# Attention scores in a fused attention and two-layer kernel: eight 64-row matmuls per step in place of four block-diagonal ones

## The chip, the cores and the metric

The kernel runs as one program on one NeuronCore of a Trainium2 chip. Its five engines each follow their own list of instructions and meet at semaphores: TensorE (PE in the profile; its weight loads are shown apart as PEld), VectorE (DVE), ScalarE (ACT), GpSimd (POOL) and SyncE (SP), which here only starts transfers. The metric is the device time of one execution in microseconds (us). Three executions of the kernel before took 1605.18, 1602.66 and 1603.51 us, a median of 1603.51.

## The reference

Attention over pooled keys and values, then two feed-forward blocks, all in float32. What matters of it:

```
B, H, S, D = 8, 8, 576, 64          # batch, heads, queries, head width
k_p = k.reshape(B, H, 72, 8, D).mean(axis=3)      # 72 pooled keys per head
v_p = v.reshape(B, H, 72, 8, D).mean(axis=3)
scores = (1 / sqrt(D)) * q @ k_p.T                # 576 x 72 per head
attn = softmax(scores)
x = (attn @ v_p), heads side by side              # 4608 tokens x 512
h = max(x @ w1, x @ w2, x @ w3); x2 = h @ w_mid   # 512 -> 768 -> 512
h = x2 @ w_in; out = (h - tanh(h)) @ w_out        # 512 -> 2048 -> 512
```

The changed lines belong to `scores`. With D = 64, one head needs a contraction over 64 rows, which is half the rows of TensorE's array.

## The kernel before

The attention and the first feed-forward block run together, over the eight batches; the second block follows, over nine tiles of 512 tokens. `ORDER` (and `ORDER_FIRST` for the first batch, `ORDER_LAST` for the last) is a list written by hand: every engine walks it, and entries "l1" and "l2" (one output block of layer 1 or 2 of batch b) alternate with entries "step" (one stage of the attention of batch b+1). So the attention of the next batch is strewn between the large matmuls of this one. The attention of batch 0 runs mostly ahead of all layers ("stepb" entries and `FIRST_STEPS`).

The queries of a batch are cut in six blocks of 96 (`TT`). Step s of a batch does up to four things on TensorE, each for another block, so that every other engine has a step's time for its part:

- `score(s-1)`: scores of 96 queries for all eight heads, into PSUM banks 4 and 5;
- `turn_q(s)`: four transpositions that bring the queries of 96 rows into `q_t`, head pairs stacked on the partitions (the even head on partitions 0 to 63, the odd one on 64 to 127);
- `turn_probs(s-2)`: eight transpositions of the softmax results;
- `attend(s-3)`: eight matmuls of values by probabilities, one per head, with 64 output columns; even heads write PSUM partitions 0 to 63, odd heads 64 to 127.

`score` before makes one matmul per pair of heads. Its stationary operand is `q_t` of that pair (128 rows, 96 columns). Its moving operand is `k_diag`, 128 rows by 144 columns: the even head's 72 keys stand on rows 0 to 63 in the first 72 columns, the odd head's on rows 64 to 127 in the last 72, and the other two quarters are zeros. The zeros are set once at the start, and ScalarE's `copy_keys` fills the two blocks for each batch. The operands are plain float32, and the profile shows two weight loads and two matmuls for each float32 matmul (not for transpositions, nor for the layers, whose operands are of type fp32r).

After a score, VectorE takes row maxima and subtracts them (`row_shift`), ScalarE takes the exponential, VectorE normalizes, TensorE transposes, ScalarE copies, `attend` follows. The scores, `probs` and `probs_t` hold the eight heads in one order, the order in which `score` writes them.

Waits that `score` has: on `q_ready` (its block of queries was copied), on `k_ready` for the first block, and on `shifted` (VectorE has read the scores before).

Of the kernel before, what the change touches and what calls it, by code (L numbers as in the profile page):

```python
# [25 lines left out]
B, H, S, D = 8, 8, 576, 64  # L26
POOL = 8
KEYS = S // POOL
# [5 lines left out]
TT = 96  # L34
JT = S // TT
PAIRS = H // 2
# [82 lines left out]
def fused_attention_mlps(nc, q, k, v, w1, w2, w3, w_mid, w_in, w_out, out):  # L119
# [4 lines left out]
    with ExitStack() as ctx:  # L124
# [57 lines left out]
        psum = ctx.enter_context(nc.psum_tensor("psum", [P, 8, BANK], F32))  # L182
# [10 lines left out]
        def x_bank(ab, j):  # L193

            return psum[:, j if isinstance(ab, int) and ab == 0 and j < 3 else 3, 0:PAIRS * TT]
# [239 lines left out]
        def _(pe):  # L435
# [29 lines left out]
            def score(ab, j):  # L465
                n = JT * ab + j
                pe.wait_ge(q_ready, n + 1)
                if j == 0:
                    pe.wait_ge(k_ready, ab + 1)
                if not (isinstance(n, int) and n == 0):  # L470
                    pe.wait_ge(shifted, n)
                for pr in range(PAIRS):
                    mm = pe.matmul(psum[0:TT, 4 + pr // 2, (pr % 2) * 2 * KEYS:(pr % 2 + 1) * 2 * KEYS],  # L473
                                   q_t[:, pr, :], k_diag[:, pr, :], start=True, stop=True)
                mm.then_inc(scored, 1)

            def turn_probs(ab, j):
# [9 lines left out]
            def attend(ab, j):  # L487
                n = JT * ab + j
                pe.wait_ge(probs_t_ready, n + 1)
                if j == 0:  # L490
                    pe.wait_ge(v_ready, ab + 1)
                if not (isinstance(ab, int) and ab == 0 and j < 3):
                    pe.wait_ge(q_ready, JT * ab + min(j + 4, JT))
                    pe.wait_ge(x_ready, n)
                for h in range(H):
                    row = (h % 2) * D
                    mm = pe.matmul(x_bank(ab, j)[row:row + D, (h // 2) * TT:(h // 2 + 1) * TT],  # L497
                                   v_pooled[:, h, :], probs_t[:, j % 2, h, :], start=True, stop=True)
                mm.then_inc(attended, 1)

            def step(ab, s):
                if 1 <= s < JT + 1:
                    score(ab, s - 1)
                if s < JT:
                    turn_q(ab, s)
                if 2 <= s < JT + 2:
                    turn_probs(ab, s - 2)
                if x_in_step(ab, s):
                    attend(ab, s - 3)
# [51 lines left out]
            for s in range(FIRST_STEPS):  # L561
                step(0, s)
            attend(0, FIRST_STEPS - 3)
            iteration(0, True)
            with pe.Fori(1, B - 2) as b:
# [471 lines left out]
```

## Time and profile before

| | |
|---|---|
| timed executions | 1602.66, 1603.51, 1605.18 us (median 1603.51) |
| profiled execution, first to last instruction | 1601.1 us; it is the only time that the page gives for this execution |
| PE busy | 1555.5 us, 97% |
| PEld busy | 1402.6 us, 88% |
| DVE busy | 999.5 us, 62% |
| ACT busy | 600.0 us, 37% |
| mean granted TensorE clock | 0.995 |
| all score matmuls (L473), busy | 57.6 us in 384 records |
| all score weight loads (L473), busy | 51.3 us in 384 records |

Busy time counts a matmul from its start to its modelled end, while the next one is already under way. So a mean of 295 ns for a score matmul is not what it costs; the cost is the distance from one start to the next, and that is read from the timeline. A group in the timeline gives the start of its first instruction, and the time from there to the end of its last. A weight load that stands under a running matmul costs nothing unless it lasts longer than that matmul's stream.

### The profile page before, as it was taken

The numbers are of one execution on the slowest core, as the hardware profiler recorded it, in microseconds if no ns is written. First come the engines' busy times: TensorE is split into PE (matmuls) and PEld (weight loads), VectorE is DVE, ScalarE is ACT, GpSimd is POOL, SyncE is SP. The second block draws the span as 40 slices with busy tenths as digits, with TensorE's granted clock in tenths as the row PEclk, the third lists the DMA queues.
The fourth block names the chain that finished last, engine by engine and source line by source line (L and its number), as shares of the span: only waits on it lengthen the run. The fifth ranks groups of instructions, "written<-read, shape, count | busy, mean of one in ns | idle before, by whom it ended". The sixth has DMA issues, their size and how long they took to land.

```text
span 1601.1 us, 25315 instructions
## 1 busy us (share of the span) xinstructions
PE 1555.5 (97%) x9824; PEld 1402.6 (88%) x9824; DVE 999.5 (62%) x1604; ACT 600.0 (37%) x1119; POOL 70.9 (4%) x38
## 2 busy tenths in 40 slices
PE   3999999999999999999988999999999999999999
PEld 3899999999999999999977888888888888888887
DVE  6776464646647465433377667667667676676766
ACT  3423333223232332232354444443444444444433
POOL 2500000000000000002022000000000000000000
PEclk9999999999999999999999999999999999999999
DMA  8441122211122222001230101000000001010000
GB/s 205 116 113 40 32 56 59 59 49 42 42 49 54 54 64 68 9 20 57 79 109 1 53 1 53 0 28 26 26 26 26 27 14 39 0 53 1 27 1 27
DMA packets 70197, 72.22 MB, mean 45 GB/s; under 512 B 40016, under 2 KB 48208, under 8 KB 70128
## 3 DMA queue, kind: packets, MB, share of 16 engines
q1 hardware_dynamic: 66384, 56.63, 12.8%
q0 software_dynamic: 3744, 14.68, 2.8%
q8 instruction: 41, 0.67, 0.2%
q14 instruction: 28, 0.23, 0.0%
HBM read 52.43 MB, written 18.87 MB: 45 GB/s over the span
## 4 chain that ended last, share of the span: by engine, by line
PE 90%; DVE 6%; ACT 1%; issue 1%; DMA 1%; SPq 0%; DVEq 0%; ACTq 0%
PE psum L527 27%; PE psum L596 24%; PE psum L582 23%; PE psum L541 9%; PE psum L473 2%; PE psum L497 2%; PE psum L483 2%; DMA v_raw<-in_v 1%; PE psum L460 1%; DVE k_pooled L841 1%; DVE g L966 1%; DVE v_sum L841 0%; DVE probs L861 0%; DVE row_sum L877 0%; DVE poly L977 0%
## 5 line engine op out<-in xcount | busy, mean ns | idle before, releaser
L527 PE MATMUL psum<-x,w 128*128 128x288 f32 x3456 | 475.6, 297 | 1.6 <-DVE x L870 1.2
L527 PEld LDWEIGHTS psum<-x,w 128*128 128x128 f32 x3456 | 463.1, 189 | 5.0 <-DVE x L870 1.4
L596 PE MATMUL psum<-w_out_s,g 128*128 128x512 f32 x1728 | 418.9, 392 | 10.3 <-DVE g L966 10.3
L596 PEld LDWEIGHTS psum<-w_out_s,g 128*128 128x128 f32 x1728 | 326.6, 189 | 80.1 <-DVE g L966 11.9
L977 DVE SCALAR_TENSOR_TENSOR poly<-poly,u_sq 128x512 f32<-128x512 f32 x144 | 102.1, 709 | 236.7 <-ACT poly L791 236.7
L783 ACT ACTIVATE u_sq<-psum 128x512 f32<-128x512 f32 x144 | 86.1, 598 | 427.2 <-PE psum L582 427.2
L582 PE MATMUL psum<-x_even,w_in_s 128*128 128x512 f32 x960 | 230.0, 389 | 0.0
L582 PEld LDWEIGHTS psum<-x_even,w_in_s 128*128 128x128 f32 x960 | 180.1, 188 | 37.5
L582 PE MATMUL psum<-x_odd,w_in_s 128*128 128x512 f32 x768 | 184.5, 389 | 0.0
L582 PEld LDWEIGHTS psum<-x_odd,w_in_s 128*128 128x128 f32 x768 | 144.1, 188 | 29.9
L541 PE MATMUL psum<-h,w_mid_s 128*128 128x288 f32 x1152 | 160.8, 297 | 0.0
L541 PEld LDWEIGHTS psum<-h,w_mid_s 128*128 128x128 f32 x1152 | 154.7, 188 | 2.4
L705 ACT ACTIVATE h<-best 128x288 fp32r<-128x288 f32 x96 | 42.6, 444 | 292.5 <-DVE best L896 292.5
L891 DVE TENSOR_TENSOR best<-psum,first_copy 128x288 f32<-128x288 f32 x96 | 43.5, 453 | 106.3 <-PE psum L527 105.5
L791 ACT ACTIVATE poly<-u_sq,shift_col 128x512 f32<-128x512 f32 x144 | 104.2, 724 | 9.9 <-DVE g L966 9.9
L966 DVE TENSOR_TENSOR g<-poly,g 128x512 fp32r<-128x512 f32 x144 | 103.6, 719 | 6.3 <-ACT g L777 1.5
L987 DVE COPY_PREDICATED poly<-is_big,psum 128x512 f32<-128x512 uint8 x144 | 104.9, 728 | 0.1
L983 DVE TENSOR_TENSOR psum<-psum,tanh_h 128x512 f32<-128x512 f32 x144 | 99.6, 691 | 0.0
L981 DVE SCALAR_TENSOR_TENSOR poly<-poly,psum 128x512 f32<-128x512 f32 x144 | 98.0, 680 | 0.0
L777 ACT ACTIVATE g<-poly 128x512 fp32r<-128x512 f32 x144 | 90.9, 631 | 5.0 <-DVE poly L987 5.0
L896 DVE TENSOR_TENSOR best<-psum,best 128x288 f32<-128x288 f32 x96 | 44.0, 458 | 73.9 <-PE psum L527 72.0
L784 ACT ACTIVATE tanh_h<-psum 128x512 f32<-128x512 f32 x144 | 85.4, 593 | 0.0
(60 smaller groups left out, 1107.1 us busy)
## 6 DMA issues: line engine op xcount, KB each, us to landing
q_raw<-in_q SPq DMA_DIRECT2D x48, 192.0 KB, 2.8
x_scratch<-x_stage SPq DMA_DIRECT2D x64, 144.0 KB, 1.8
x_raw<-x_scratch SPq DMA_DIRECT2D x9, 1024.0 KB, 5.2
out<-out_stage SPq DMA_DIRECT2D x36, 256.0 KB, 2.1
v_raw<-in_v SPq DMA_DIRECT2D x15, 576.0 KB
k_raw<-in_k SPq DMA_DIRECT2D x14, 576.0 KB
stage_a<-in_moe_w POOLq DMA_DIRECT2D x6, 768.0 KB, 6.7
stage_b<-in_moe_w_out POOLq DMA_DIRECT2D x4, 1024.0 KB, 6.6
```

Of the source, the lines that this page charges most:

```text
L527: mm = pe.matmul(psum[:, bank, 0:NH], w123[:, ws, n, c, m * P:(m + 1) * P], x[:, xs, c, h * NH:(h + 1) * NH], start=(c == 0 and ws + xs == ...
L541: mm = pe.matmul(psum[:, bank, 0:NH], w_mid_s[:, ws, m, c * P:(c + 1) * P], h1[h][:, xs, m, :], start=(m == 0 and ws + xs == 0), stop=(m = ...
L582: mm = pe.matmul(psum[:, 4 + m % 4, :], w_in_s[:, ws, c, m * P:(m + 1) * P], xs_tile[:, xs, c, :], start=(c == 0 and ws + xs == 0), stop=( ...
L596: mm = pe.matmul(psum[:, j, :], g[:, m % 4, gs, j * P:(j + 1) * P], w_out_s[:, m // 4, ws, m % 4, :], start=(m == 0 and gs + ws == 0), sto ...
L777: nc.scalar.activation(g[:, m % 4, 0, :], poly[:, m % 2], ACT.Copy).then_inc(g_hi_ready, 1)
L783: nc.scalar.activation(u_sq[:, m % 2], bank, ACT.Square).then_inc(sq_done, 1)
L791: nc.scalar.activation(poly[:, m % 2], u_sq[:, m % 2], ACT.Square, bias=shift_col[:, 0:1])\
L966: nc.vector.tensor_tensor(g[:, m % 4, 1, :], poly[:, m % 2], as_f32(g[:, m % 4, 0, :]), ALU.subtract).then_inc(g_ready, 1)
L977: nc.vector.scalar_tensor_tensor(out=p, in0=p, scalar=OFFSET, in1=u, op0=ALU.add, op1=ALU.mult)\
L981: nc.vector.scalar_tensor_tensor(out=p, in0=p, scalar=C2, in1=bank, op0=ALU.mult, op1=ALU.mult)
L983: nc.vector.tensor_tensor(bank, bank, tanh_h[:, m % 2], ALU.subtract).then_inc(dve_step, 1)
L987: nc.vector.copy_predicated(p, is_big[:, m % 2], bank).then_inc(h_drained, 1)
```

## The change

`score` makes one matmul per head in place of one per pair. The even head uses rows 0 to 63 of `q_t` and of `k_diag`, the odd head rows 64 to 127, and each only its own 72 columns of keys. The zero quarters are no longer read (they are still set). Even heads write bank 4 and odd heads bank 5, where before pairs 0 and 1 wrote bank 4 and pairs 2 and 3 bank 5. The order of heads in `probs` and `probs_t` is therefore all even heads, then all odd ones, and `attend` picks its probabilities by `(h % 2) * PAIRS + h // 2`. The semaphore is raised by the last of the eight matmuls, as before by the last of four.

```
                 for pr in range(PAIRS):
-                    mm = pe.matmul(psum[0:TT, 4 + pr // 2, (pr % 2) * 2 * KEYS:(pr % 2 + 1) * 2 * KEYS],
-                                   q_t[:, pr, :], k_diag[:, pr, :], start=True, stop=True)
+                    for odd in range(2):
+                        rows = slice(odd * D, (odd + 1) * D)
+                        mm = pe.matmul(psum[0:TT, 4 + odd, pr * KEYS:(pr + 1) * KEYS],
+                                       q_t[rows, pr, :], k_diag[rows, pr, odd * KEYS:(odd + 1) * KEYS],
+                                       start=True, stop=True)
                 mm.then_inc(scored, 1)
...
                 for h in range(H):
                     row = (h % 2) * D
                     mm = pe.matmul(x_bank(ab, j)[row:row + D, (h // 2) * TT:(h // 2 + 1) * TT],
-                                   v_pooled[:, h, :], probs_t[:, j % 2, h, :], start=True, stop=True)
+                                   v_pooled[:, h, :], probs_t[:, j % 2, (h % 2) * PAIRS + h // 2, :], start=True, stop=True)
```

The place of the scores in TensorE's list stays. In a stretch of the first batch's list, before the change (96x144 is stationary columns by moving columns; a float32 matmul counts once here):

```order
L541 MATMUL psum<-h_0,w_mid_s 128x288 x36
L473 MATMUL psum<-k_diag,q_t 96x144 x4
L460 MATMUL psum<-ident,q_raw 128x96 x4
L483 MATMUL psum<-ident,probs 72x96 x8
L497 MATMUL psum<-probs_t,v_pooled 64x96 x8
L527 MATMUL psum<-x,w 128x288 x36
```

The same stretch of the changed kernel, whose later lines have numbers higher by 3 (the score is L475 there):

```order
L544 MATMUL psum<-h_0,w_mid_s 128x288 x36
L475 MATMUL psum<-k_diag,q_t 96x72 x8
L460 MATMUL psum<-ident,q_raw 128x96 x4
L486 MATMUL psum<-ident,probs 72x96 x8
L500 MATMUL psum<-probs_t,v_pooled 64x96 x8
L530 MATMUL psum<-x,w 128x288 x36
```

Four matmuls of 144 moving columns became eight of 72, between the same neighbours; nothing changed its place, and the lists of the other engines are the same but for line numbers.

## Rows read from the trace of the kernel before

**Rows 1.** Page, part 1: engine busy us (share of the span) xinstructions

```profile
PE 1555.5 (97%) x9824; PEld 1402.6 (88%) x9824; DVE 999.5 (62%) x1604; ACT 600.0 (37%) x1119; POOL 70.9 (4%) x38
```

**Rows 2.** By stretches, columns: us, then busy time of each engine, PEclk, DMA

```profile
130.00:709.00 579.00, 578.72 (x4871) 568.55 (x4870) 320.09 (x525) 172.70 (x361) 1.52 (x2) 1.00 0.18 47
```

**Rows 3.** Waits of PE over the span: us in total, times, longest us

```profile
PE psum L473 <- DVE probs L861: 5.4, 1, 5.4
PE psum L483 <- DVE probs L883: 4.6, 4, 2.0
PE psum L473 <- ACT q_t L665: 0.6, 1, 0.6
```

**Rows 4.** Timeline of PE, one step of batch 2: start us, us, engine, line

```profile
298.97 1.14 PE L473 MATMUL psum<-k_diag,q_t 128*96 128x144 f32 x8
299.94 0.50 PE L460 MATMUL psum<-ident,q_raw 96*128 96x96 f32 x4
300.28 0.82 PE L483 MATMUL psum<-ident,probs 96*72 96x96 f32 x8
301.03 0.88 PE L497 MATMUL psum<-probs_t,v_pooled 72*64 72x96 f32 x16
301.84 0.54 PE L541 MATMUL psum<-h,w_mid_s 128*128 128x288 f32 x2
```

**Rows 5.** Timeline of PE and PEld, single instructions at the borders of score and attend

```profile
298.70 0.43 PE L541 MATMUL psum<-h,w_mid_s 128*128 128x288 f32 x2
...
301.66 0.25 PE L497 MATMUL psum<-probs_t,v_pooled 72*64 72x96 f32 x2
...
301.03 0.14 PEld L497 LDWEIGHTS psum<-probs_t,v_pooled 72*64 72x64 f32 x2
...
153.37 0.29 PE L541 MATMUL psum<-h,w_mid_s 128*128 128x288 f32 x1
...
153.59 0.88 PE L497 MATMUL psum<-probs_t,v_pooled 72*64 72x96 f32 x16
```

**Rows 6.** By line: xcount, duration ns min/median/max, first and last start

```profile
L473 PEld LDWEIGHTS psum<-k_diag,q_t x384: 159/163/284, 20.5 to 708.6; 128*96 128x96 f32 x192
...
L497 PEld LDWEIGHTS psum<-probs_t,v_pooled x768: 132/137/137, 36.5 to 722.4; 72*64 72x64 f32 x192
L497 PE MATMUL psum<-probs_t,v_pooled x768: 246/246/298, 36.5 to 722.5; 72*64 72x96 f32 x192
...
L460 PEld LDWEIGHTS psum<-ident,q_raw x192: 137/140/230, 19.0 to 691.5; 96*128 96x128 f32 x192
...
L541 PE MATMUL psum<-h,w_mid_s x1152: 288/295/406, 97.1 to 799.0; 128*128 128x288 f32 x192
```

**Rows 7.** Timeline of PE: a score behind an attend, start-up; one a batch earlier

```profile
37.34 1.22 PE L473 MATMUL psum<-k_diag,q_t 128*96 128x144 f32 x8
...
204.31 1.14 PE L473 MATMUL psum<-k_diag,q_t 128*96 128x144 f32 x8
```

**Rows 8.** Chain that ended last, in the start-up: start us, us, what

```profile
27.16 0.68 DVE row_max L857
...
31.34 0.68 DVE row_max L857
...
35.69 0.68 DVE row_max L857
...
39.12 0.77 DVE probs L883
...
39.93 0.87 PE psum L483 x8
...
41.68 0.91 PE psum L497 x16
```

**Rows 9.** Timeline in the start-up: the second score, its reader's turn

```profile
28.76 2.21 PE L473 MATMUL psum<-k_diag,q_t 128*96 128x144 f32 x8 [5.37 <-DVE probs L861]
...
31.26 0.75 DVE L857 TENSOR_REDUCE row_max<-psum 96x8 f32<-96x576 f32 x1
```

## The prediction

> **What bounds the kernel now.** I read the page's busy times first: TensorE is busy for 97% of the span [rows 1]. Busy time alone proves little for an engine whose matmuls overlap, so the table by stretches came next. From 130 to 709 us, where six batches' steps lie between layers, TensorE is busy 578.72 of 579.00 us, at full granted clock (1.00), and VectorE only 320 [rows 2]. The waits then say whether the scores ever wait: one time 5.4 us and one time 0.6 us, both in the start-up [rows 3]. So in the steady part no other engine decides anything about a score; a step costs what TensorE's own spacing makes it cost, and every 10 ns there is 10 ns of the result. What VectorE and ScalarE do with the scores is off the path.
>
> The spacing is read from the timeline of one step [rows 4]. From the first score matmul (298.97) to the first transposition (299.94) lie 0.97 us for 8 records, 0.122 us each, which is 0.85 ns for each of 144 moving columns. The transpositions of 96 columns agree: four from 299.94 to 300.28, 0.085 us each. There are 48 score blocks (384 records, eight each [rows 6]).
>
> **What attend already shows.** The eight matmuls of attend write two halves of the columns, so they are an example of two tiles side by side, though of column halves, not row halves. The last two of its 16 records both start at about 301.66 and the first at 301.03 [rows 4, 5]: eight pairs, seven distances in 0.63 us. The first distance also holds a load with no cover: the longest attend matmul lasts 298 ns, the median 246 [rows 6], so 0.05 for 64 columns. The others are then (0.63 - 0.05) / 7 = 0.083 us for two matmuls: the two halves stream together, at the pace of one. It has two prices:
>
> - *Entering.* From a layer's last matmul to the first of attend is 153.59 - 153.37 = 0.22 us [rows 5]; from a layer's to a score's it is 0.13 (the two L541 matmuls from 298.70 end at 299.13, the last of them lasts 0.29, so it started at 298.84; the score starts at 298.97 [rows 4 to 6]). So 0.09 more, and the first weights are then loaded without cover.
> - *Leaving.* From the last pair (301.66) to the layer's first (301.84) is 0.18 where the pair's stream is 0.083: 0.10 us of nothing, and again an uncovered load, 406 against 295 ns for 128 columns, 0.11 [rows 5, 6].
>
> The Trainium skill, "TensorEngine Tiling (Array Packing)", Key Properties, says that a change of tiling mode (not of tile) drains TensorE. The trace agrees for column halves, with these 0.09 to 0.10 us; no row of this trace shows it for row halves.
>
> **The load.** What a load costs when nothing covers it goes with its columns: 0.05 us for 64 and 0.11 for 128 as above. For the 96 columns of `q_t` the score behind an attend lasts 1.22 us where the steady one lasts 1.14 [rows 4, 7]: 0.08. Now this load lies under a stream of 0.122 and is free. After the change each stream has 72 columns, 72 x 0.85 ns = 0.061, while the load still has 96 columns. I take it that half the rows do not make it shorter, since attend's loads over 72 rows lie on the same line as the layers' over 128. So the load of 0.08 becomes the pace of each tile, not the stream: 0.082 with the small gap between two.
>
> **The sum for one step,** from the start of the layer's last matmul to where the first transposition really streams.
> Before: 0.13 to the first score, 0.97 for the eight: 1.10 us.
> After, with two row halves side by side as attend's column halves are: 0.22 entering, 0.08 first load, seven more distances of 0.082 = 0.57, 0.01 for the second half (attend's pairs stand this close), 0.06 last stream, 0.10 leaving, and about 0.06 for the transposition's load, which was covered before (loads of `q_raw` last 140 ns, those of attend 137, of which 0.05 shows when uncovered [rows 6]): 1.10 us.
> The difference is 0.00, with an uncertainty of about 0.03 from rounding. The streamed columns halve and what they free goes to the load, to two drains and to two uncovered loads.
>
> The reading order of `probs_t` in attend moves no instruction and costs nothing. VectorE and ScalarE see the same shapes. The wait on `scored` is raised by the last matmul as before; its reader had slack (VectorE's 320 of 579 us [rows 2]).
>
> **How many steps count.** The first four scores lie in the start-up, where the chain runs over VectorE, row maximum to row maximum (27.16, 31.34, 35.69), and reaches TensorE only with a transposition and an attend [rows 8]. The second score ends at 30.97 and its reader begins at 31.26 [rows 9]. These four neither give nor take unless a block grows by over 0.3 us there. The other 48 - 4 = 44 are on the path. 44 x 0.00 = 0. Against the profiled execution's own 1601.1 us of span the sum is 1601.1; the median of the runs lies 2.4 above that span, so 1603.5.
>
> **The unknown: what two row halves do.** No row shows it, so I bound one step's block. From below, both halves stream together, all loads are hidden, and nothing drains: 8 x 0.061 = 0.49 in place of 0.97. From above, every load waits for the one before and both drains are paid: 16 x 0.082 = 1.31 and 0.33 of borders. I take the middle case above, because the nearest row, attend, shows both the concurrency and the drains.
>
> **The rivals.**
>
> *Loads one after the other (slower).* The two halves hold different rows of the same 96 columns, and their loads may use one path, which attend's column halves did not share. Place: between a pair's two loads. Then 0.22 + 0.08 + 15 x 0.082 + 0.06 + 0.10 + 0.06 = 1.75 us, 0.65 more, times 44 = 28.6: 1632. It decides as soon as 16 loads of 0.08 outlast 0.97. For it: the load is already longer than the stream. Against it: attend's first two loads start together at 301.03 and end at 301.17 [rows 5], no longer than one alone.
>
> *No concurrency (slower).* The halves write the same 96 PSUM partitions, attend's did not; if streams take turns while loads hide, 0.22 + 0.08 + 15 x 0.061 + 0.06 + 0.10 + 0.06 = 1.44. If the array does not split at all and has no drains, 16 x 0.082 + 0.13 = 1.44 too: here the change does not do what it says. Either is +0.34, times 44 = 15: 1618.5.
>
> *No drain (faster).* If row halves need no change of mode, the borders stay as they are: 0.13 + 8 x 0.082 = 0.79, -0.31, times 44 = -13.6: 1590. With hidden loads as well, 0.13 + 0.49 = 0.62, -0.48, times 44 = -21: 1582.5. For it: nothing here shows a row split that drains. Against: attend pays at every border of two kinds. The Trainium skill, "TensorEngine Tiling (Array Packing)", Theoretical Speedup, offers up to 2x for a small dimension of at most 64, which is this lower end. "TensorE: Matmul & The Clock Gate", LDWEIGHTS, speaks against it: a load's time goes with its columns and the contraction depth does not matter. The trace agrees as far as it reaches, with 0.05, 0.08 and 0.11 us for 64, 96 and 128 columns.
>
> **How the numbers follow.** Loads as the pace, drains paid, halves side by side: 0.50, at 1603.5, its own range 1602 to 1605. Loads in a row: 0.16, at 1632. No concurrency: 0.18, at 1618.5. No drain: 0.16, at 1582 to 1590. What a measurement of this kernel can tell from no change is about 0.2%, 3.2 us, or 0.07 us a step. The chances are then faster 0.16, same 0.50, slower 0.34. The range takes the first case and both slower ones, 1600 to 1633, and leaves out the faster one.
>
> **What would show it.** Right: in a steady step, score's 16 records in eight close pairs about 0.08 apart; 0.22 from the layer's last matmul to the first; the first distance longer by the load; about 0.16 from the last pair to the transposition; the stretch of steady batches still fully busy and as long as before, 94.66 us a batch (the same score at 204.31 and 298.97 in two consecutive ones [rows 4, 7]). Wrong: distances of 0.08 with single records (loads in a row), 0.06 with single records (streams take turns), 0.13 at the entry (no drain), or a new wait of TensorE on another engine behind a score.

## The result and the profile after

The changed kernel took 1612.04, 1613.73, 1617.24, 1622.96 and 1625.31 us, a median of 1617.24; the kernel before, in five executions, 1602.87. The ratio is 1.0089, with a 95% interval of 1.0059 to 1.012: slower by 0.9%. The forecast was 1603.5 us and no change. Two things are odd at first sight: the executions of the changed kernel lie 13 us apart, where those of the kernel before lie within 3; and the profiled one (1613.73 us, span 1611.9) has almost nothing to show in the scores.

The same stretch of a step in the changed kernel's timeline of TensorE, which answers to [rows 4] (start us, us, engine, line; L475 is the score):

```profile
304.43 0.90 PE L475 MATMUL psum<-k_diag,q_t 64*96 64x72 f32 x16
305.26 0.55 PE L460 MATMUL psum<-ident,q_raw 96*128 96x96 f32 x4
305.65 0.82 PE L486 MATMUL psum<-ident,probs 96*72 96x96 f32 x8
306.40 0.88 PE L500 MATMUL psum<-probs_t,v_pooled 72*64 72x96 f32 x16
307.21 1.06 PE L544 MATMUL psum<-h,w_mid_s 128*128 128x288 f32 x6
```

The last layer matmul starts at 304.21 (the first row below has two of them from 304.08 on, and the second starts 0.13 behind the first), so the entry is 0.22. The last pair of score records starts at 305.08:

```profile
304.08 0.43 PE L544 MATMUL psum<-h,w_mid_s 128*128 128x288 f32 x2
...
305.08 0.25 PE L475 MATMUL psum<-k_diag,q_t 64*96 64x72 f32 x2
```

From 304.43 to 305.08 are seven distances, 0.085 each after the 0.06 that the uncovered load leaves over the pace, and 0.18 from the last pair to the transposition. The forecast had 0.22, 0.082 and 0.16. From the layer's last matmul to the first of `turn_probs` it is 305.65 - 304.21 = 1.44 us; before it was 300.28 - 298.84 = 1.44 [rows 4]. The step costs what it did.

So does a batch, mostly. The keys' transpositions (L446) come once a batch. Before, from the timeline of TensorE:

```profile
159.25 0.42 PE L446 MATMUL psum<-ident,k_pooled 72*128 72x72 f32 x4
...
253.92 0.41 PE L446 MATMUL psum<-ident,k_pooled 72*128 72x72 f32 x4
...
348.58 0.42 PE L446 MATMUL psum<-ident,k_pooled 72*128 72x72 f32 x4
```

After:

```profile
159.93 0.42 PE L446 MATMUL psum<-ident,k_pooled 72*128 72x72 f32 x4
...
259.26 0.42 PE L446 MATMUL psum<-ident,k_pooled 72*128 72x72 f32 x4
...
353.92 0.42 PE L446 MATMUL psum<-ident,k_pooled 72*128 72x72 f32 x4
...
448.57 0.42 PE L446 MATMUL psum<-ident,k_pooled 72*128 72x72 f32 x4
...
549.26 0.42 PE L446 MATMUL psum<-ident,k_pooled 72*128 72x72 f32 x4
```

Before, 94.66 us every time. After, 99.33, 94.66, 94.65, 100.69. Two batches are as long as before, two are longer by 4.7 and 6.0 us, which is the 10.8 us by which the spans differ (the 0.7 us that it had lost by 159.93 it gets back later). What happens in the long ones stands in the waits of TensorE from 100 to 760 us (us in total, times, longest), a line that the kernel before does not have:

```profile
PE psum L530 <- issue: 7.7, 2, 4.5
```

And in the timeline at the first of them:

```profile
248.93 0.88 PE L500 MATMUL psum<-probs_t,v_pooled 72*64 72x96 f32 x16
...
253.02 0.84 PE L530 MATMUL psum<-x,w 128*128 128x288 f32 x2 [3.21 <-issue]
```

"issue" means that no semaphore released it. The matmul behind the gap is the first of TensorE's loop body, the one before it is the last: the 3.2 us stand exactly at the branch back of `pe.Fori(1, B - 2)`. Behind it TensorE also runs at the lower of its two clock levels, 1.2 in place of 2.4 GHz (a granted share of 0.50; busy times of the engines are in between):

```profile
253.00:256.10 3.10, 3.08 (x13) 3.09 (x14) 0.00 (x0) 0.00 (x0) 0.00 (x0) 0.50 0.75 207
```

So a gap of 3.2 us costs 4.7. The third trace of it is in the page's table of queues (packets, MB, share). Before, then after:

```profile
q8 instruction: 41, 0.67, 0.2%
```

```profile
q8 instruction: 60, 0.98, 0.3%
```

These are transfers of instructions, 16 KB each. Between 345 and 439 us neither kernel has a single one, so the loop's code stays where it is from that pass to the next. Between 245 and 339 the changed kernel has nine. That made the theory (A): the loop's code no longer always stays near the sequencer, and when it does not, the branch back waits for a transfer. The rival (B): the row halves themselves stall TensorE.

The Trainium skill, "Runtime: NRT & Kernel Launch", Instruction fetch mechanics, bears on this: it gives TensorE a store of 128 KiB of instructions, 2048 of them, refilled in 16 KiB blocks of 256, and says that a taken branch whose target lies outside a window of two blocks waits for a transfer. The size of the transfers and the place of the stall agree. The window of two blocks does not, nor does the purely sequential prefetch that the section also states: in both kernels TensorE branches back over more than six blocks' worth of instructions without a transfer and without a stall.

### The profile page after: what moved, and what is told of

Same layout as the page of the kernel before. It is cut to its first block, busy times and chain, and to the rows that moved or that the text cites. A ratio compares the mean times of both kernels' runs of the same rounds, so it can differ in the third digit from the quotient of the medians.

```text
span 1611.9 us, 26083 instructions
## 1 busy us (share of the span) xinstructions
PE 1560.8 (97%) x10208; PEld 1397.0 (87%) x10208; DVE 999.0 (62%) x1604; ACT 600.3 (37%) x1119; POOL 70.9 (4%) x38
## 4 chain that ended last, share of the span: by engine, by line
PE 90%; DVE 6%; ACT 1%; issue 1%; DMA 1%; SPq 0%; DVEq 0%; ACTq 0%
PE psum L530 27%; PE psum L599 24%; PE psum L585 23%; PE psum L544 9%; PE psum L500 2%; PE psum L475 2%; PE psum L486 2%; PE psum L460 1%; DMA v_raw<-in_v 1%; DVE k_pooled L844 1%; DVE g L969 1%; DVE v_sum L844 0%; DVE poly L980 0%; DVE probs L864 0%; DVE row_sum L880 0%
```

## The experiments

Times are compared with the kernel before on the same chip, whose medians are 1603.4 to 1604.2 us. "Transfers" are those of the instruction queue. Transfers and stalls are those of the one traced execution of each kernel.

**e1: no branch back.** TensorE's loop in the changed kernel is written out.

```
-            with pe.Fori(1, B - 2) as b:
+            for b in range(1, B - 2):
```

> The changed kernel, but TensorE's loop over batches 1 to 5 is written out, so that its list has no branch back there. Theory A (the loop's code grew past what stays near the sequencer; the block behind a branch back has to be fetched again and TensorE waits 3 to 5 us for it): no idle 'issue' stretch of TensorE at a loop's edge, the score still 0.66 us from first to last record, about 1604 us (before plus 0.8 from the start-up), and runs within 3 us of each other; more 16 KB instruction transfers than the 60 of the changed kernel, since every batch's code is fetched once. Theory B (the row halves themselves make TensorE stall now and then, wherever they stand): still 1612 to 1625 us.

Measured: 1606.22 us (1605.32 to 1607.53), ratio 1.0017 [1.0007, 1.0026]; 69 transfers, and no "issue" wait of TensorE at any batch's edge. Eleven of the fourteen microseconds are gone while every score is still in halves. So rival B falls. 2.5 us remain, 94.90 a batch in place of 94.66 among them.

**e2: eight matmuls, full rows.** As many instructions as in the changed kernel, no halves.

```
-                        rows = slice(odd * D, (odd + 1) * D)
...
-                                       q_t[rows, pr, :], k_diag[rows, pr, odd * KEYS:(odd + 1) * KEYS],
+                                       q_t[:, pr, :], k_diag[:, pr, odd * KEYS:(odd + 1) * KEYS],
```

> Eight score matmuls of 72 columns as in the changed kernel, with the same number of instructions, but over all 128 rows (the zero quarters are read), so no row halves and no change of mode. Both theories: 16 records 0.08 us apart, 0.34 us more a step than before, 44 steps, 15 us: 1618 us without stalls. Theory A (size of the loop's code): the stalls at the loop's edge are there too, 5 us each, 1 to 4 of them: 1623 to 1638 us. Theory B (row halves): no stall, 1618 us.

Measured: 1623.54 us (1619.3 to 1634.72), ratio 1.0129 [1.0079, 1.0178]. From its timeline and waits:

```profile
306.81 1.50 PE L474 MATMUL psum<-k_diag,q_t 128*96 128x72 f32 x16
308.14 0.49 PE L460 MATMUL psum<-ident,q_raw 96*128 96x96 f32 x4
```

```profile
PE psum L529 <- issue: 4.7, 1, 4.7
```

16 records take 1.33 us in place of 0.97, 0.083 each, which fits a load of 96 columns that is now longer than the stream (e6 and e7 test this); that is the 0.36 us a step that "no concurrency" was priced at. And the stall is there without any row half.

**e3 and e4: outside the loop, inside the loop.** Old and new scores stand side by side behind a condition, which attend's index follows:

```
+            def halves(ab, j):
+                return isinstance(ab, int)          # e3; e4: not isinstance(ab, int)
```

> Row halves only for the batches whose attention stands outside TensorE's loop (0, 1 and 7), the old scores inside it: the loop's code has its old length but lies at another place. Theory A by length: no stall, 1603 to 1604 us. Theory A by place (where the loop begins against the 16 KB blocks): stalls, 1612 us or more. Theory B: 1603 to 1606 us, since few row-half scores are left.

> Row halves only for the scores inside TensorE's loop (batches 2 to 6), the old scores for batches 0, 1 and 7. Theory A: stalls as in the changed kernel, 1611 to 1624 us, and none of the 0.8 us lost in the start-up. Theory B: the same. A start-up like that of before would show that the 0.8 us comes from the row halves of batch 0.

Measured: e3 1606.64 us (ratio 1.002 [1.001, 1.0029]), 42 transfers, no stall in the trace (one execution of ten, untraced, took 1611.37 us, 4.7 above the median, so a stall in it cannot be ruled out). e4 1622.55 us (1621.43 to 1625.86), ratio 1.0114 [1.0097, 1.0131], and a stall at each of the four branches back:

```profile
PE psum L539 <- issue: 13.3, 4, 3.5
```

That is worse than the changed kernel, though e4 has fewer row halves. I read both as "the length of the loop's code decides", and e3's 2.9 us as the start-up. The first was too quick, as e11 and e12 showed.

**e5 to e7: what sets the pace of a half.** e5 makes the even heads first, then the odd ones:

```
-                for pr in range(PAIRS):
-                    for odd in range(2):
+                for odd in range(2):
+                    for pr in range(PAIRS):
```

> The changed kernel, but score makes the four even heads first and then the four odd ones, so that neighbours in TensorE's list use the same row half. Theory 1 (two neighbours run together only where they use different halves): about one pair in the middle runs together, 15 distances of 0.085 in place of 7, so the score lasts 1.2 to 1.3 us from first to last record in place of 0.66. Theory 2 (each half has a queue of its own that reaches four matmuls ahead): 0.66 us as in the changed kernel.

e6 loads 72 of the 96 columns, so the scores of the last 24 queries of each block are left out (their rows in PSUM are set to zero once at the start). e7 streams 96 keys in place of 72, so its odd heads get other heads' keys:

```
-  psum[0:TT, 4 + odd, pr * KEYS:(pr + 1) * KEYS], q_t[rows, pr, :], ...
+  psum[0:KEYS, 4 + odd, ...], q_t[rows, pr, 0:KEYS], ...            # e6
+  psum[0:TT, 4 + odd, pr * KEYS:pr * KEYS + TT], ..., k_diag[rows, pr, 0:TT]   # e7
```

> The changed kernel, but each score loads only the first 72 of the 96 columns of its queries (the scores of the last 24 queries of each block are left out). Theory load (the 96-column load sets the pace of a half): the first load shows 0.06 us in place of 0.08, the distance between pairs falls from 0.085 to about 0.063, where the stream of 72 columns takes over, and the score lasts 0.51 us in place of 0.66. Theory array (what sets 0.085 is a fixed time of a pair of halves, or the stream): 0.085 and 0.66 as before.

> The changed kernel, but each score streams 96 columns of keys in place of 72 (the first 96 of its pair; odd heads get other heads' keys, so their scores are not the reference's). Theory load: the stream of 0.082 now fills what the load of 0.08 left empty, the distance stays at 0.085 and the score at 0.66 us. Theory stream (columns set the pace): a third more, 0.11 us and 0.86 us.

The score in the timelines of e5, e6 and e7 and what follows it:

```profile
319.34 1.30 PE L475 MATMUL psum<-k_diag,q_t 64*96 64x72 f32 x16
320.57 0.55 PE L460 MATMUL psum<-ident,q_raw 96*128 96x96 f32 x4
```

```profile
318.39 0.74 PE L476 MATMUL psum<-k_diag,q_t 64*72 64x72 f32 x16
319.06 0.55 PE L461 MATMUL psum<-ident,q_raw 96*128 96x96 f32 x4
```

```profile
318.82 0.92 PE L475 MATMUL psum<-k_diag,q_t 64*96 64x96 f32 x16
319.67 0.55 PE L460 MATMUL psum<-ident,q_raw 96*128 96x96 f32 x4
```

With its 0.25 us of last matmul taken off, the score lasts 0.65 us in the changed kernel, 0.49 with the short load (or 0.16 less from start to transposition: 0.67 against 0.83), and 0.67 with a third more columns streamed. Columns loaded set the pace; columns streamed were free. With the halves in blocks of four it lasts 1.05: neither theory of e5. The odd half's first record starts at 319.74, with the even half's fifth of eight. So work for the other half is reached some records ahead, but not eight. Alternating the halves is what lets them run fully together. The times of the three (1620.04, 1619.14, 1615.99 us) are of one execution each, with 0, 3 and 2 stalls, and say little else.

**e8: a version meant to win.** The score right behind attend, to save a change of mode; the loop written out.

```
+                late = x_in_step(ab, s)
-                if 1 <= s < JT + 1:
+                if 1 <= s < JT + 1 and not late:
                     score(ab, s - 1)
...
                 if x_in_step(ab, s):
                     attend(ab, s - 3)
+                if 1 <= s < JT + 1 and late:
+                    score(ab, s - 1)
```

(and `q_t` with two buffers.)

> A version meant to win: TensorE's loop written out as in the first run, two buffers for the turned queries, and, in the steps that have an attend, the score placed right behind it, so that one change of mode lies between them in place of a return to full rows and columns on both sides. From the changed kernel's borders: layer to score 0.22 and score to transposition 0.18 with 0.06 of load go, attend to score 0.18 with 0.08 and score to layer 0.18 with 0.11 come: about 0.14 us less for each of 4 steps a batch, 4 us in all. Against the 1606 of the first run that gives 1602, against before 0.1% faster or the same. Rival: the later score makes VectorE late and TensorE waits for the softmax: 1605 or more, with waits on probs in TensorE's rows.

Measured: 1622.59 us (1621.73 to 1623.26), ratio 1.0117 [1.0101, 1.0134]. The borders shrank as priced, 0.18 from attend to score and 0.18 to the layer, but the timeline shows a new wait ahead of attend:

```profile
299.11 0.82 PE L486 MATMUL psum<-ident,probs 96*72 96x96 f32 x8
...
299.81 0.47 ACT L671 ACTIVATE q_t<-psum 128x384 f32<-128x384 f32 x1
...
300.54 0.88 PE L500 MATMUL psum<-probs_t,v_pooled 72*64 72x96 f32 x16 [0.61 <-ACT q_t L671]
```

The score had stood between the layer and `turn_q`, and ScalarE used that time to finish the layer's `h` (L711) before its copy of the queries, for which attend waits: the moved microsecond had been the cover of this copy. A batch takes 95.97 us in place of 94.90, and five times 1.07 us is about a third of the 15.0 us by which e8's trace is longer than e1's (1619.9 against 1604.9). The larger part, 8.5 us, is lost before the keys' transpositions of the third batch (170.28 against 161.82), and most of it is the softmax wait of the rival. The waits of TensorE from 0 to 155 us, e8 and then e1:

```profile
PE psum L486 <- DVE probs L889: 10.2, 7, 3.5
```

```profile
PE psum L486 <- DVE probs L886: 3.0, 4, 1.5
```

**e9 and e10.** e9 is the kernel before with the loop written out (the edit of e1). e10 has the halves outside the loop and in half of the scores inside it (`isinstance(ab, int) or j < 3`).

> The kernel before, with TensorE's loop over batches 1 to 5 written out, as a control for the first run (1606.2 us, 95 us a batch where the loop has 94.66). If the 0.24 us more a batch comes from writing the loop out (the last batch of the old kernel, which stands outside its loop, already shows transposition to attend at 0.37 and 0.21 us in place of 0.18), this kernel has it too: 1604 to 1605.5 us, 94.9 us a batch, and what is left of the first run's 2.5 us is the start-up of the row halves. If it comes from the row halves: 1603 to 1604 us and 94.66 a batch.

> Row halves for all scores outside TensorE's loop, and inside it for the first three of the six blocks of a batch only: the loop's code grows by half of what the change adds. If the limit lies close to the old length, the block behind the branch back is fetched again here too: at least one stall of 3 to 5 us, 1609 us or more. If it lies nearer to the new length: no stall, no instruction transfers between the second and the last pass, 1604 to 1607 us as for the row halves outside the loop only.

Measured: e9 1604.76 us, ratio 1.0006 [0.9997, 1.0016], 94.92 a batch: the 0.24 us a batch of e1 belong to writing the loop out. e9 has 66 transfers where the kernel before has 41. Nothing but TensorE's loop was touched, so the queue carries TensorE's instructions: 25 more transfers for four more passes of some 1660 instructions, about one for each 256 or so. e10 1606.74 us, ratio 1.002 [1.0011, 1.003], no stall in the trace, 42 transfers (here too one untraced execution of ten, 1611.67 us, lies 4.9 above the median). By then it looked like a limit of length between e10 and the changed kernel.

**e11 and e12: batch 0 alone, batches 1 and 7 alone.** Meant for e3's 2.9 us; the loop is the old one in both.

> Row halves for the scores of batch 0 alone, the old scores everywhere else: what is left of the third run's 2.9 us. Theory start-up (TensorE is busy for less of the time while its clock is at the lower level, and gets to the higher one later: in the changed kernel's profile the fifth score still takes 1.2 us at 37.66 where before it takes the full-clock 0.94 at 37.34): 1606 to 1607 us, the first layer starting near 45.3 in place of 43.7. Rival (the 2.9 us come from batches 1 and 7): 1603 to 1604.5 us.

> Row halves for the scores of batches 1 and 7 alone. Theory start-up: same as before, 1603 to 1604.5 us. Rival: 1606 to 1607 us.

Measured: 1631.83 us (ratio 1.018 [1.016, 1.02]) and 1629.37 us (1.0153 [1.0139, 1.0166]), the slowest of all, both with 77 transfers. The timeline of e11 at a branch back:

```profile
249.73 0.88 PE L508 MATMUL psum<-probs_t,v_pooled 72*64 72x96 f32 x16
253.73 5.23 PE L539 MATMUL psum<-x,w 128*128 128x288 f32 x26 [3.12 <-issue]
260.96 1.47 PE L539 MATMUL psum<-x,w 128*128 128x288 f32 x7 [2.00 <-issue]
```

Both expectations fell, and so did "length": this loop is the old one to the instruction. What e11 and e12 share is that 96 more instructions of TensorE (6 scores by 16: eight matmuls and eight loads more in each) stand ahead of the loop, where e3 has 192 and no stall. So the place counts. With 256 instructions in a block, a shift of 192 is one of -64. I then put the runs so far on one scale, after the fact: by how many instructions the loop's end has moved against the 256-instruction grid, counting 16 for each changed score, ahead of the loop or in it. The scale is relative to the kernel before; where the border itself lies is not known.

| run | ahead, inside | end moved, modulo 256 | transfers | branches back with a stall, of 4 |
|---|---|---|---|---|
| e3 | 192, 0 | -64 | 42 | 0 |
| e10 | 192, 48 | -16 | 42 | 0 |
| before | 0, 0 | 0 | 41 | 0 |
| changed kernel, e2, e5, e6, e7 | 192, 96 | +32 | 60, 51, 42, 69, 60 | 2, 1, 0, 3, 2 |
| e4 | 0, 96 | +96 | 77 | 4 |
| e11, e12 | 96, 0 | +96 | 77, 77 | 4, 4 |

Each stalled pass costs nine transfers: one shortly ahead of the branch back and eight behind it. In the changed kernel's trace they start at 248.6 us and, the first of the eight, at 250.0; the stalled matmul starts at 253.02. At the branches back without a stall there is none.

**e13 to e15: the place tested.** e13 is the changed kernel with old scores in the first two of batch 0 (`not (isinstance(ab, int) and ab == 0 and j < 2)`); e14 and e15 are the kernel before with halves in the first one or three.

> The changed kernel, but the first two scores of batch 0 are the old ones, so 32 fewer instructions stand ahead of TensorE's loop; the loop itself is that of the changed kernel. Place theory: with about 1660 instructions in the old loop (6.5 blocks of 256) and 1756 in the new one (6.9), the runs so far fit a limit of 7 blocks if the old loop begins 64 to 132 instructions into a block, and the changed kernel's, 192 later, so close to the limit of 36 that its passes go either way. 32 earlier it fits: no stall, 42 or 43 instruction transfers, and what remains of the time is the start-up: 1604 to 1607 us. Length theory (1756 instructions are too many anywhere): stalls as in the changed kernel, 1612 us or more.

> The kernel before with the row halves in the first score of batch 0 alone: 16 more instructions ahead of the old loop. Place theory: the old loop begins about 100 instructions into a block and may begin as late as 132, so it still fits: no stall, 41 or 42 instruction transfers, 1603 to 1605 us. If any shift hurts: stalls and 1610 us or more.

> The kernel before with the row halves in the first three scores of batch 0 alone: 48 more instructions ahead of the old loop. Place theory: it now begins at about 148, past 132, and touches 8 blocks: fetched anew in each pass, 77 instruction transfers, four stalls or more, 1620 to 1632 us. If instead only 96 hurts for another reason: 1603 to 1606 us.

Measured: e13 (end at 0) 1605.57 us, ratio 1.001 [1.0001, 1.0019], 42 transfers and no stall, with 46 of 48 scores in halves and the loop of the changed kernel to the instruction. TensorE is busy in the whole of a stretch inside that of [rows 2] (same columns), and its keys' transpositions are 94.65 apart:

```profile
345.00:439.00 94.00, 94.00 (x841) 91.00 (x840) 53.82 (x86) 28.20 (x59) 0.00 (x0) 1.00 0.20 50
```

e14 (+16) 1603.56 us, ratio 0.9999 [0.999, 1.0008], 41 transfers, no stall. e15 (+48) 1607.88 us (1603.16 to 1613.93), ratio 1.0021 [1.0008, 1.0035], 50 transfers and one stall:

```profile
PE psum L539 <- issue: 3.1, 1, 3.1
```

The place theory holds in its sign for all three. e13 is the strongest of them: the loop is that of the changed kernel, 32 fewer instructions stand ahead of it, and the stalls are gone. The border was wrong for e15: I had expected a stall in every pass at +48, and it is a toss-up there (one branch back of four in the trace, executions 11 us apart) as at +32; only +96 stalled at all four in each trace. The likely picture, which fits every trace with the loop in it, is that the block behind the loop's last one is fetched shortly before the branch back, when the end lies past a block's border, and takes the place of the loop's first. That the first block is the one lost was argued from the order of the transfers, not tested.

## Why the prediction was wrong

*What bounds the kernel.* Right, and it stayed right in every pass without a stall.

*The sum for one step.* Right: 0.00 forecast, 0.00 measured, with both halves side by side, the load as the pace (0.085 for 0.082; e6 and e7 confirm it) and both drains paid (0.22 entering for 0.22; 0.18 leaving for 0.16). The forecast for the load, that half the rows do not shorten it, held too: the median load of the score lasts 162 ns, before 163 [rows 6]. The Trainium skill, "TensorEngine Tiling (Array Packing)", Key Properties, says that a change of tiling mode drains TensorE; the trace agrees for row halves too, with an entry of 0.22 us as for column halves, where the full rows of e2 have 0.13.

*"44 x 0.00 = 0."* This step failed. It counted what the change adds to a step by its time alone, and not that eight more matmuls and eight more loads stand in the list. The sentence that every 10 ns of a step are 10 ns of the result holds only if nothing but the instructions' own spacing reaches the end; the place of the instructions matters too. 96 more of them inside the loop and 192 ahead of it moved the loop's end by 32 against the grid of 256, and in the trace TensorE waited 3.2 and 4.5 us at two of the four branches back, plus about 1.5 each for the lower clock behind it. At 4.7 to 6.0 us each, two to four such passes would give the five times; only the traced one was seen. The views to read were there: the instruction queue's line in the page and its silence between the second and the last pass of the loop.

*The start-up.* The first four scores were costed at nothing, and almost rightly: e13, which has nearly all of the new cost but not the stalls, is 0.1% slower than before, 1605.57 against 1603.48. Its batches are not longer, and its keys' transpositions of the third batch come at 162.25 us against 159.25, as late as its whole span is longer (1604.1 against 1601.1). So the loss stands ahead of them. The times of e11 and e12 were drowned by the stalls, but their traces settle which scores it belongs to: the first layer begins at 45.08 us in e11 (batch 0 in halves) and at 43.62 in e12 (batches 1 and 7). Over all traces with TensorE's order of before it begins at 42.8 to 43.9 us where at most one score of batch 0 is new, and at 45.1 to 47.6 where three or more are. What is longer is the last work of batch 0, the third `turn_probs` and the attends behind it, in the kernel before:

```profile
39.93 0.85 PE L483 MATMUL psum<-ident,probs 96*72 96x96 f32 x8 [1.03 <-DVE probs L883]
40.71 1.85 PE L497 MATMUL psum<-probs_t,v_pooled 72*64 72x96 f32 x32
```

and in the changed one:

```profile
39.84 1.48 PE L486 MATMUL psum<-ident,probs 96*72 96x96 f32 x8
41.26 2.83 PE L500 MATMUL psum<-probs_t,v_pooled 72*64 72x96 f32 x32
```

The same instructions take 1.6 us more. That is what a lower clock would do, and the fifth score agrees (1.56 us at 37.66 where the steady one takes 0.90), but the rows of these stretches show no granted clock below 1.00, so the level is inferred from the durations. Why the faster pace comes later is open. Less busy time in the early scores is not the reason: e2's second score takes longer than that of before, 2.80 us against 2.21, and its third `turn_probs` lasts 1.49 us all the same.

*The rivals.* The measured 1617.24 lies near "no concurrency" (1618.5), and the range holds it, by accident: in the trace the halves do run side by side. Only e2 shows what that rival would have looked like, 0.36 us a step, with stalls on top.

## What to carry to other kernels

Halving the streamed columns gains nothing where a weight load of the same 96 columns becomes the pace and each change between full array and halves costs a drain and an uncovered load; compare load with stream before splitting. When an edit changes the number of instructions in or ahead of a loop on a busy engine, look at the instruction transfers and at "issue" gaps behind its branch back, and take two placements of the same code before judging it: here the same old loop took 1603 or 1632 us by what stood ahead of it. A wide spread between executions of one program can be a sign of it: here 13 us against 3.

## What the hardware showed that was not expected

- A loop on TensorE of about 1660 instructions (1592 matmuls and loads in the trace, the rest waits, register work and the branch; 6.5 blocks of 256) runs pass after pass without a transfer of instructions, and one of about 1760 does too (e13), if its end lies well; moved by 96, the shorter one is fetched anew in each of four passes, nine transfers of 16 KB each (e11, e12).
- A stall of 3.1 to 4.7 us at the branch back is followed by a stretch at the lower clock level: 3.1 us at a granted 0.50 in the changed kernel, 6.9 us at 0.51 behind the 4.7 us of e2.
- Two float32 matmuls on different row halves run together when they are neighbours in the list: their records start 7 ns apart (the two from 305.08 to 305.33 last as long as one). With the 16 records in blocks of eight they overlap only in part (1.05 us against 0.65 alternating and 1.33 with full rows); there the odd half's first record, at 319.74, starts ahead of the even half's last three, so the records do not all start in the order of the list.
